# First layer and attention of a two-layer kernel: token tiles of 512 in place of 384

### Which function is being tuned?

```python
BATCH, HEADS, SEQ, D = 4, 8, 768, 64
# attention, for each chunk c of 32 tokens:
l_start, r_end = max(0, c_start - 16), min(S, c_end + 8)
k_full = concat([mem_k, k[:, :, l_start:r_end]]);  v_full = concat([mem_v, v[:, :, l_start:r_end]])
a = softmax(q_c @ k_full.T / sqrt(D));  out[:, :, c_start:c_end] = a @ v_full
# x: 3072 tokens x 512
h = x @ w_in;  g = max(h, 0) + alpha * min(h, 0);  x = g @ w_out      # first layer, 512 -> 2048 -> 512
h = x @ w_in2; g = h * sigmoid(1.702 * h);         y = g @ w_out2     # second layer, same sizes
```

### What was edited?

A tile now has 512 tokens, so there are six, and a tile can begin in one sequence and end in the next. `lay_out` cuts the attention inputs accordingly, and there are three masks in turn in place of two. To make room, the loads of a pair's q, k and v have a ring of two buffers in place of four (the third and fourth early pairs are put where the weights come later), and the output tile of the first layer is written into the x buffer in place of one of its own. The pair loads are issued at a lag of 6 steps in place of 4. Units come four to a tile, every 7 steps, in place of three or two, every 10. In the prologue the order of scores and values and the counts of `keep_clock` are different. The first loads of the down ring of the second layer are issued after the last tile's stores.

```diff
-WQ = 3 * CHUNK
-TOK = 4 * WQ
-TPB = SEQ // TOK
-TILES = BATCH * TPB
+TOK = 512
+TILES = BATCH * SEQ // TOK
+MASKS = 3
+PAIR_RING = 2
-UNIT_EVERY = 10
+UNIT_EVERY, UNITS_EACH = 7, 4
-EXP_LAG, NORMAL_LAG, TURN_LAG, VALUE_LAG = 1, 2, 4, 5
+EXP_LAG, NORMAL_LAG, TURN_LAG, VALUE_LAG, LOAD_LAG = 1, 2, 4, 5, 6
...
-        y_out = at("y_out", place["g_lo"], [P, KC, TOK])
-        pair_raw = at("pair_raw", place["y_out"], [P, PAIRS, PAIR])
+        pair_raw = at("pair_raw", place["g_lo"], [P, PAIR_RING, PAIR])
+        raw_third = at("raw_third", place["w_hi"] - PAIR * 4, [P, PAIR])
+        raw_fourth = at("raw_fourth", place["w_lo"] - PAIR * 4, [P, PAIR])
+        first_raw = [pair_raw[:, 0, :], pair_raw[:, 1, :], raw_third, raw_fourth]
...
-            def load_pair_in(n, p):
-
-                sp.wait_ge(head_ready, n - PAIRS + 1)
-                sp.dma_start(pair_raw[:, p, :], pair_qkv[n]).then_inc(pair_loaded[p], DMA)
+            def load_pair_in(n, p, before):
+
+                sp.wait_ge(head_ready, n - before + 1)
+                slot = p % PAIR_RING
+                sp.dma_start(pair_raw[:, slot, :], pair_qkv[n]).then_inc(pair_loaded[slot], DMA)
...
-                    sp.dma_start(x2[:, c, bass.ts(t, TOK)], y_out[:, c, :]).then_inc(y_stored, DMA)
+                    sp.dma_start(x2[:, c, bass.ts(t, TOK)], x_raw[:, c, :]).then_inc(y_stored, DMA)
...
-                    for p in after(k, 4, first):
-                        if more or p < 2:
-                            load_pair_in(PAIRS * (t + 1) + p + 2, (p + 2) % PAIRS)
+                    for p in after(k, LOAD_LAG, first):
+                        if more or p < PAIR_RING:
+                            load_pair_in(PAIRS * (t + 1) + p + PAIR_RING, p, PAIR_RING)
...
             for j in range(UP_RING):
                 load_up(0, j)
+            store_y(TILES - 1)
             for j in range(DOWN_RING):
                 load_down(0, j)
-            store_y(TILES - 1)
...
             def take_pair(n, p, t):
                 act.wait_ge(head_ready, n + 1)
                 act.wait_ge(x_lo_done, KC * t)
+                act.wait_ge(y_stored, ONE_FREE + DMA * KC * (t - 1))
...
-            def take_y(t):
+            def take_y(t, attention):
                 for c in range(KC):
                     act.wait_ge(y_ready, KC * t + c + 1)
-                    act.wait_ge(y_stored, ONE_FREE + DMA * KC * t)
-                    act.activation(y_out[:, c, :], p_y[c][:, 0:TOK], ACT.Copy).then_inc(y_taken, 1)
+                    if attention:
+                        act.wait_ge(x_lo_done, KC * (t + 1) + c + 1)
+                    else:
+                        act.wait_ge(y_stored, ONE_FREE + DMA * KC * t)
+                    act.activation(x_raw[:, c, :], p_y[c][:, 0:TOK], ACT.Copy).then_inc(y_taken, 1)
...
             pe.wait_ge(zeros_ready, 1)
-            keep_clock(10)
+            keep_clock(8)
             score(0, 0, early=True)
-            keep_clock(4)
+            keep_clock(3)
             score(1, 1, early=True)
             pe.wait_ge(ident_ready, 1)
-            keep_clock(8)
-            score(2, 2, early=True)
-            keep_clock(6)
+            keep_clock(14)
             turn(0, 0, early=True)
             keep_clock(3)
             values(0, 0, early=True)
-            score(3, 3, early=True)
-            keep_clock(5)
+            score(2, 2, early=True)
+            keep_clock(8)
             turn(1, 1, early=True)
             keep_clock(3)
             values(1, 1, early=True)
-            keep_clock(8)
+            score(3, 3, early=True)
+            keep_clock(5)
             up(0, 0, True, [0])
             up(0, 1, True, [0])
```

More of the change, by code:

```diff
@@ L51 @@
 DMA = 16
-G_FREE, H_FREE, RAW_FREE, ONE_FREE = GRING - 1, 2, 2, 1
+G_FREE, H_FREE, RAW_FREE, UNIT_FREE, ONE_FREE = GRING - 1, 2, 2, 2, 1
 USES = FB - 1
@@ L142, in build @@
         pair_inv = at("pair_inv", place["pair_total"], [P, 2, 2 * QUADS])
-        spare = at("spare", place["pair_split"], [P, TOK + 4 * 128 + 4 * D])
-        assert place["pair_inv"] <= place["spare"]
-        w_hi = at("w_hi", place["spare"], [P, FB, 2 * MODEL], F32R)
+        w_hi = at("w_hi", place["pair_inv"], [P, FB, 2 * MODEL], F32R)
         w_lo = at("w_lo", place["w_hi"], [P, FB, 2 * MODEL], F32R)
-        x_raw = at("x_raw", place["w_lo"], [P, KC, TOK])
-        x_hi = at("x_hi", place["x_raw"], [P, KC, TOK], F32R)
+        x_hi = at("x_hi", place["w_lo"], [P, KC, TOK], F32R)
         x_lo = at("x_lo", place["x_hi"], [P, KC, TOK], F32R)
         g_raw = at("g_raw", place["x_lo"], [P, 2, TOK])
-        g_hi = at("g_hi", place["g_raw"], [P, GRING, TOK], F32R)
+        x_raw = at("x_raw", place["g_raw"], [P, KC, TOK])
+        g_hi = at("g_hi", place["x_raw"], [P, GRING, TOK], F32R)
         g_lo = at("g_lo", place["g_hi"], [P, GRING, TOK], F32R)
-        y_out = at("y_out", place["g_lo"], [P, KC, TOK])
-        pair_raw = at("pair_raw", place["y_out"], [P, PAIRS, PAIR])
+        pair_raw = at("pair_raw", place["g_lo"], [P, PAIR_RING, PAIR])
+        raw_third = at("raw_third", place["w_hi"] - PAIR * 4, [P, PAIR])
+        raw_fourth = at("raw_fourth", place["w_lo"] - PAIR * 4, [P, PAIR])
+        first_raw = [pair_raw[:, 0, :], pair_raw[:, 1, :], raw_third, raw_fourth]
         attn = at("attn", place["pair_raw"], [P, 2, QUADS, 2, KEYS])
-        pair_mask = at("pair_mask", place["attn"], [P, TPB, QUADS, KEYS], mybir.dt.bfloat16)
+        pair_mask = at("pair_mask", place["attn"], [P, MASKS, QUADS, KEYS], mybir.dt.bfloat16)
         zeros = g_lo[:, 0, :]
@@ L166, in build @@
         x_mix = at("x_mix", place["x_all"], [P, 2, NT])
-        xs_hi = at("xs_hi", place["spare"], [P, PRODUCTS, 2, NT], F32R)
+        xs_hi = at("xs_hi", place["pair_inv"], [P, PRODUCTS, 2, NT], F32R)
         xs_lo = at("xs_lo", place["w_hi"], [P, PRODUCTS, 2, NT], F32R)
-        gs_hi = at("gs_hi", place["spare"] + early, [P, PRODUCTS, 2, NT], F32R)
+        gs_hi = at("gs_hi", place["pair_inv"] + early, [P, PRODUCTS, 2, NT], F32R)
         gs_lo = at("gs_lo", place["w_hi"] + early, [P, PRODUCTS, 2, NT], F32R)
-        top = at("top", place["spare"] + 2 * early, [P, 2, 2, NT])
+        top = at("top", place["pair_inv"] + 2 * early, [P, 2, 2, NT])
         bottom = at("bottom", place["w_hi"] + 2 * early, [P, 2, 2, NT])
@@ L178, in build @@
         totals = [top[:, 0], top[:, 1], bottom[:, 0], bottom[:, 1], rest[:, 0], rest[:, 1], rest[:, 2]]
[L179 to L182, removed]
+        down_ring = at("down_ring", place["rest"], [P, DOWN_RING, 2, 2, 2 * P], F32R)
+        up_ring = at("up_ring", place["down_ring"], [P, UP_RING, 2, 2, 2 * P], F32R)
+        assert place["x_mix"] <= place["pair_inv"]
+        assert place["g_lo"] <= place["down_ring"]
+        assert place["x_raw"] <= place["g_mix"] and place["g_raw"] <= place["hidden"]
         p_h = [ps(f"p_h{i}") for i in range(2)]
@@ L235, in build, with units_of @@
         block = ctx.enter_context(nc.Block())
-        def units_of(t, count):
-            return [count * (t - 1) + i if count == 3 else 12 + count * (t - 5) + i for i in range(count)]
+        def units_of(t):
+            return [UNITS_EACH * (t - 1) + i for i in range(UNITS_EACH)]
         def up_count(n, j, i):
@@ L324, in load_early @@
             def load_early(n):
-                sp.dma_start(pair_raw[:, n, 0:PV], pair_qkv[n, :, 0:PV]).then_inc(pair_loaded[n], DMA)
+                sp.dma_start(first_raw[n][:, 0:PV], pair_qkv[n, :, 0:PV]).then_inc(pair_loaded[n], DMA)
             def load_early_values(n):
-                sp.dma_start(pair_raw[:, n, PV:PAIR], pair_qkv[n, :, PV:PAIR]).then_inc(values_loaded[n], DMA)
-            def load_pair_in(n, p):
-                sp.wait_ge(head_ready, n - PAIRS + 1)
-                sp.dma_start(pair_raw[:, p, :], pair_qkv[n]).then_inc(pair_loaded[p], DMA)
+                sp.dma_start(first_raw[n][:, PV:PAIR], pair_qkv[n, :, PV:PAIR]).then_inc(values_loaded[n], DMA)
+            def load_pair_in(n, p, before):
+                sp.wait_ge(head_ready, n - before + 1)
+                slot = p % PAIR_RING
+                sp.dma_start(pair_raw[:, slot, :], pair_qkv[n]).then_inc(pair_loaded[slot], DMA)
             def load_weights(i):
@@ L404, in _ @@
             load_weights(6)
-            load_pair_in(PAIRS, 0)
+            load_pair_in(PAIRS, 0, PAIRS)
             load_weights(7)
-            load_pair_in(PAIRS + 1, 1)
+            load_pair_in(PAIRS + 1, 1, PAIRS)
             load_weights(8)
@@ L458, in _ @@
             for freed, count in ((g_used, G_FREE), (g_done, H_FREE), (g_lo_done, RAW_FREE), (y_stored, ONE_FREE),
-                                 (y_taken, ONE_FREE), (unit_lo_done, ONE_FREE), (unit_stored, ONE_FREE),
+                                 (y_taken, ONE_FREE), (unit_lo_done, UNIT_FREE), (unit_stored, ONE_FREE), (unit_summed, ONE_FREE),
                                  (x_hi_done, KC), (x_lo_done, KC), (head_taken, PAIRS)):
@@ L472, in sum_unit @@
```

(63 more changed lines are left out.)

### What did one profiled run look like?

How to read it: one execution, slowest core, us unless ns; L and a number is a source line. 1 busy time by engine, 2 the same in 40 slices (tenths; PEclk the granted TensorE clock), 3 DMA queues, 4 the chain that set the end, 5 groups by cost and what they waited for, 6 DMA issues and landing times.

```text
span 1089.1 us, 21005 instructions
## 1 busy us (share of the span) xinstructions
PE 1077.1 (99%) x8303; PEld 975.4 (90%) x8303; DVE 697.1 (64%) x1006; ACT 404.4 (37%) x674; POOL 411.9 (38%) x320
## 2 busy tenths in 40 slices
PE   8999999999999999999999999999999999999997
PEld 7999999999999999999999988888888888888886
DVE  6665565545646546545536264778887698797778
ACT  4443333333324333333333144344354245344330
POOL 4661332343343333313335223355343373324234
PEclk9999999999999999999999999999999999999999
DMA  8541444535435426323242076666777666676445
GB/s 312 186 177 38 155 157 174 177 106 193 157 117 198 152 92 222 129 95 135 82 175 88 18 263 194 194 194 194 267 223 242 194 192 193 194 250 214 169 138 172
DMA packets 80213, 185.82 MB, mean 171 GB/s; under 512 B 5376, under 2 KB 9472, under 8 KB 80128
## 3 DMA queue, kind: packets, MB, share of 16 engines
q1 hardware_dynamic: 62976, 146.83, 40.9%
q10 hardware_dynamic: 17152, 37.75, 9.4%
HBM read 142.61 MB, written 41.94 MB: 169 GB/s over the span
## 4 chain that ended last, share of the span: by engine, by line
PE 94%; DVE 2%; issue 1%; DMA 1%; ACT 1%; POOL 0%; POOLq 0%; SPq 0%; DVEq 0%; ACTq 0%
PE p_y L1159 8%; PE p_h L1141 8%; PE p_y L1160 8%; PE p_y L1161 8%; PE p_h L1142 8%; PE p_h L1143 8%; PE p_y L1171 6%; PE p_y L1170 6%; PE p_y L1169 6%; PE p_h L1171 4%; PE p_h L1169 3%; PE p_h L1170 3%; PE p_score L1121 2%; PE p_score L1171 2%; PE p_turn L1171 2%; PE p_score L1170 2%
## 5 line engine op out<-in xcount | busy, mean ns | idle before, releaser
L525 POOL TENSOR_TENSOR gs_lo<-hidden,gs_hi 128x1024 fp32r<-128x1024 f32 x60 | 154.4, 2576 | 273.9 <-ACT gs_hi L725 273.9
L455 POOL TENSOR_TENSOR g_lo<-g_raw,g_hi 128x384 fp32r<-128x384 f32 x112 | 120.9, 1079 | 307.6 <-ACT g_hi L600 307.6
L847 DVE TENSOR_SCALAR g_raw<-p_h,alpha_sb 128x384 f32<-128x384 f32 x124 | 76.3, 615 | 211.5 <-PE p_h L1143 209.5
L1159 PE MATMUL p_y<-g_hi,w_hi 128*128 128x384 f32 x512 | 175.9, 344 | 0.0
L1160 PE MATMUL p_y<-g_lo,w_hi 128*128 128x384 f32 x512 | 171.5, 335 | 0.0
L1161 PE MATMUL p_y<-g_hi,w_lo 128*128 128x384 f32 x512 | 171.4, 335 | 0.0
L1141 PE MATMUL p_h<-x_hi,w_hi 128*128 128x384 f32 x496 | 169.7, 342 | 0.0
L1143 PE MATMUL p_h<-x_hi,w_lo 128*128 128x384 f32 x496 | 165.8, 334 | 0.0
L1142 PE MATMUL p_h<-x_lo,w_hi 128*128 128x384 f32 x496 | 165.8, 334 | 0.0
L600 ACT ACTIVATE g_hi<-g_raw 128x384 fp32r<-128x384 f32 x128 | 67.3, 526 | 261.1 <-DVE g_raw L849 261.0
L1169 PE MATMUL p_y<-gs_hi,down_ring 128*128 128x512 f32 x336 | 130.9, 390 | 1.0 <-DVE rest L958 1.0
(11 more groups left out here) (148 smaller groups left out, 2002.1 us busy)
## 6 DMA issues: line engine op xcount, KB each, us to landing
up_ring<-pairs SPq DMA_DIRECT2D x84, 512.0 KB, 4.2
down_ring<-pairs SPq DMA_DIRECT2D x84, 512.0 KB, 4.3
pair_raw<-pair_qkv SPq DMA_DIRECT2D x28, 960.0 KB, 5.5
pairs<-pair_split ACTq DMA_DIRECT2D x16, 1024.0 KB, 5.0
pairs<-pair_split ACTq DMA_DIRECT2D x16, 768.0 KB, 3.6
w_ring<-weights SPq DMA_DIRECT2D x16, 512.0 KB, 3.4
w_raw<-halves ACTq DMA_DIRECT2D x16, 512.0 KB, 6.7
x<-y_out SPq DMA_DIRECT2D x32, 192.0 KB, 3.0
```

Source lines behind the costliest of these rows:

```text
L455: pool.tensor_tensor(g_lo[:, f % GRING, :], g_raw[:, f % 2, :], g_hi[:, f % GRING, :], ALU.subtract).then_inc(g_lo_done, 1)
L525: pool.tensor_tensor(gs_lo[:, j], source, gs_hi[:, j], ALU.subtract).then_inc(gs_lo_pool, 1)
L847: dve.tensor_scalar(g, h, 0.0, alpha_sb[:, f:f + 1], ALU.min, ALU.mult).then_inc(part_done, 1)
L1159: pe.matmul(o, w_hi[:, f, cols], g_hi[:, s, :], start=(f == 0), stop=False)
```

### How long did it take before?

| | |
|---|---|
| time, median of 3 runs | 1090.99 us (1090.43 to 1091.44) |
| the profiled execution: time, span | 1091.02 us, 1089.1 us |
| TensorE (PE) busy | 1077.1 us, 99% of the span |
| TensorE weight loads (PEld) busy | 975.4 us, 90% |
| VectorE (DVE) busy | 697.1 us, 64% |
| ScalarE (ACT) busy | 404.4 us, 37% |
| GpSimd (POOL) busy | 411.9 us, 38% |
| mean granted clock | 0.997 |
| chain of waits that ended last, share of TensorE | 94% |

### What happened to the run time?

About level: a run takes 0.37% less time than it did.

The changed kernel takes 1087.1 us (median of 9 runs, 1086.2 to 1088.1), the kernel before 1091.34 us beside it: a ratio of 0.9963, with a 95% interval of 0.9952 to 0.9973. It is faster by about 4 us, where 13 were forecast, and lies 1 us above the upper end of the forecast range (1086 us).

The account below looks back on a forecast made before the run. The prediction took TensorE to bound both stages. Its terms summed as 1091 - 10 - 10 + 7 + 1 = 1079 us, less a little where tile 0 waited for weight splits: 1078 us, range 1071 to 1086.

Parts of the forecast that it names:

- Fewer, wider matmuls: First layer: 3,072 dense matmuls of 384 columns become 2,304 of 512, 532 us becoming 522 us, 10 us less.
- Fewer pairs of attention: Attention among the matmuls: 28 pairs at 2.25 us (63 us) become 20 at 2.65 us (53 us), 10 us less.
- No wait inside the tiles: Tiles: the longer steps give pair loads, x buffer and units their time, so no wait is expected.
- The strongest argument for the other side: Tiles: ring of two pairs or denser units hold up TensorE some 4 us in each of five; about 1098 us; slower 0.06.
- A small term: Tile 0: a little less time where it waited for weight splits, taking the sum from 1079 to 1078 us.
- The prologue: Before tile 0 runs dense: four pairs grow by a third, score 2 comes after values 0; 4 to 9 us more, taken as 7.
- The start of the second layer: Second layer's start: stores and first down weights queue ahead of later up weights, 1 us more.
- the first term: First layer's dense matmuls, all counted: 532 us become 522 us, 10 us less.

### Why was the forecast too low by 9 us?

**The main cause.** TensorE bounds the kernel in all its tiles. The change took 19.9 us out of them and gave 16.8 us back at two places where TensorE was not kept fed: 12.1 us in the prologue, up to the last low part of x of tile 0, and 4.7 us from the last tile's outputs on. The forecast had 8 us for the two together; the 8.8 us above that are its error. What is left is 3.1 us in the traces and about 4 us in the times (1087.1 against 1091.34 us).

**Fewer, wider matmuls: right.** It was said that 3,072 matmuls at 0.173 us would become 2,304 at 0.2267 us, 10 us less. The trace has 0.2267 us, and in the last tile of the kernel before 347 intervals from 559.73 to 619.88 us are 0.1733 us each. Both are the columns at 2.4 GHz (160 and 213.3 ns) and the same 13.3 ns besides, so 768 fewer matmuls are worth 10 us. The weight loads were busy for 90% of the span before. Had they set the interval, it would not have grown by just the time of the 128 added columns, 53.3 ns.

**Fewer pairs of attention: right in kind, 3 us too good.** The forecast put the attention of a pair of heads at 2.65 us for 512 tokens, against 2.25 us for 384; the outputs of the tiles give 2.80 us, against 2.26 us. (Two slips in the working of the 2.25 us cancel: the four output copies of a tile were taken to spread over 2 us, which are 1.6 us there, and what was left, 54.7 us, was put as 54.) So 28 pairs at 2.26 us (63 us) became 20 at 2.80 us (56 us): 7 us less, not 10. That the tiles still save 19.9 us, the 20 of the forecast, is luck of the count. The forecast counted all dense matmuls. Of these, 27 come before the last low part of x and 9 behind the last tile's first output; without those 36 the wider ones save 12 us (3,036 x 0.1733 against 2,268 x 0.2267), and with the 7 us of the pairs that makes 19.

**No wait inside the tiles: right.** The ring of two pairs, the output written into the x buffer and the denser units cause no wait of TensorE between 60 and 600 us: it is busy for every microsecond of it. The strongest argument for the other side, some 4 us of waits in each of five tiles, did not come true. A small term, 1 us for tile 0 waiting less for weight splits, has nothing to show for it: neither kernel has such a wait of TensorE.

**The prologue: the step that failed.** It was put at 4 to 9 us, taken as 7, from pairs grown by a third and a softmax that VectorE does in order. Measured are 12.1 us (the last low part of x at 44.7 in place of 32.6 us). The forecast named the new order of scores and values, and gave it no price of its own; the early loads and ScalarE it did not name. Put alone into the kernel with tiles of 384, the new order takes that point from 32.6 to 37.3 us, about 4.8 us; from there the larger tile takes it to 44.7 us, 7.3 us. So the size in the new order cost about what was forecast for everything, and the order came on top. The split depends on the path, as the two overlap: in the order of before the larger tile takes the point to 44.1 us, 11.5 us by itself. Three things stand behind it.
- At 384 tokens the order costs 5 us of the kernel's time: put in alone, it made 1095.94 us of 1090.92 us. The softmax of pair 2 then starts only behind the values of pair 0, and VectorE idles: 7.1 us there, 8.5 us in the changed kernel. The idle matmuls of the prologue changed with it, and were not tried apart.
- The early loads were limiting too. All sixteen DMA engines are full from 5 to 20 us (410 to 418 GB/s; before, 342 GB/s in the last five of these), and the loads of the pairs have grown by a third. With the order of before put back alone, the changed kernel took 1086.51 us, not told apart from its 1087.1 us, though two runs of six took 1082.3 and 1083.5 us. TensorE then waited 3.5 us for the q and k of pair 2, whose scores start at 13.8 us, against 10.9 us in the kernel with tiles of 384. With the loads of pairs 2 and 3 ahead of weight loads as well, the copy of pair 0 ahead of one weight split and the exponentials of pair 1 ahead of another, the kernel took 1083.0 us, and tile 0 was done 3.6 us earlier. With the order of before and the moved copy alone it took 1084.78 us. So a late load can hide what the order costs. The loads moved alone were not tried.
- A part is in-order blocking on ScalarE. The copy of pair 0's probabilities stood behind the split of weight block 1, whose load landed at 15.2 us; TensorE idled 2.3 us, its granted clock was 0.63 from 15 to 20 us, and 64 value matmuls took 3.62 us in place of 2.06 us. With the copy moved ahead, tile 0 ended 2.2 us earlier (1085.07 us), and the slow clock moved to pair 1. The clock itself seems to matter little here: in the kernel with only the down loads moved, which has the same prologue, it was 0.51 and 0.50 from 15 to 25 us, against 0.63 and 0.69, and tile 0 ended within 0.1 us of the same time.

Of the 12.1 us, 3.7 us are recovered by these edits together (low part of x at 41.0 us), 2.3 us of them by the copy alone (42.4 us). In the remaining 8.4 us are the larger work per pair, stretches at the lower clock, and a hole of 3.4 us in TensorE's stream for which the profile shows no wait. How they divide was not separated. The hole opens at the same matmul of the program in three kernels, at different times, which points to late instructions; that is not shown.

**The start of the second layer: right in kind, 1 us in place of 4.7.** It was said that stores and down weights would queue ahead of up weights, and 1 us was put down for it without a working. They did: a 512 KB load took 8.98 us to land, where the median is 4.3 us. The trace has 2.28 us idle and seven matmuls at or near the lower clock, which cost another 1.5 us or so; another 0.5 us are the wider matmuls behind the last tile's first output. Issuing three of the four down loads 80 us earlier, ahead of the last stores, brought the layer from 468.4 back to 464.5 us; it took 464.2 us before. The Trainium skill says ("DMA: Bandwidth & Descriptors", section "Queues, rings and completion order") that on each DMA engine the descriptors of one issuing queue are consumed in ring order. The trace agrees: the up load behind 3 MB of stores and down loads lands late, and with 1.5 MB taken out from ahead of it the wait ends. Whether the place in the queue or the traffic of that stretch counts was not parted.

So the failed steps are terms of the sum: the prologue with 12.1 us in place of 7, above all for an order that had no price, and the start of the second layer with 4.7 in place of 1. With both as measured, 1091 - 20 + 12.1 + 4.7 is 1087.8 us. If all dense matmuls stay in the first term, as the forecast had them, the three misses are 10.7 in place of 7, 4.2 in place of 1, and 7 us saved by the pairs in place of 10.

### What carries over to other kernels?

The larger tile saved fixed costs in the steady part and made the start longer by more than a third of its vector work: the first data were larger, what stood behind them in the queue landed later (weight block 1 at 15.2 us in place of 13.7), and in-order engines passed that on. Price the prologue as a chain (load, scores, softmax, transposes, copy, values), not by scaling its work, and try pairs of edits where two causes may hide each other. When a change moves loads behind others in one queue, look for the first load behind them and compare its landing with its use; add the slow matmuls that may follow a stall to the stall.

### What did the hardware show?

The fixed part of a matmul was 13.3 ns at 2.4 GHz for 384 and for 512 columns (intervals of 173.3 and 226.7 ns, columns of 160 and 213.3 ns). At 1.2 GHz there was none: 0.426 us for 512 columns is 426.7 ns of columns and nothing more. The Trainium skill says the same in kind ("TensorE: Matmul & The Clock Gate", section "Wait — 56ns, not 53.3ns?": start to start is the columns at 1.2 GHz exactly, and at 2.4 GHz the columns and about 2.5 ns). The trace agrees at the lower clock, and has 13.3 ns in place of 2.5 at the higher one for these fp32r matmuls, each with a weight load of its own; the measurement decides here.

The same stall did not always bring the lower clock. In the changed kernel the matmuls behind a wait of 2.28 us ran at or near it for 3.1 us. In the one with the order of before and the earlier copy, the wait was 2.30 us, and the matmuls behind it started every 0.23 to 0.33 us until 632.0 us; only then came seven intervals of 0.43 us. In three other kernels (the earlier copy alone, the order of before alone, and the one with the pair loads moved), TensorE waited 1.7 to 1.9 us and a little later 0.7 us, and the granted clock was 1.00 throughout. The second layer took 468.4 us in the first two and 467.2 to 467.4 us in the three, so the lower clock was worth about 1 us.
